# Slots' softmax turned by VectorE in 32 by 32 blocks, and read in sixteen steps of 32 rows

**Profiler page.** How to read it: one execution, slowest core, us unless ns; L and a number is a source line. 1 busy time by engine, 2 the same in 40 slices (tenths; PEclk the granted TensorE clock), 3 DMA queues, 4 the chain that set the end, 5 groups by cost and what they waited for, 6 DMA issues and landing times.

```text
span 1273.3 us, 20101 instructions
## 1 busy us (share of the span) xinstructions
PE 1251.8 (98%) x6680; PEld 1023.8 (80%) x6681; DVE 685.1 (54%) x1552; ACT 449.8 (35%) x728; POOL 87.3 (7%) x113
## 2 busy tenths in 40 slices
PE   7999999999999999999999999999999999999997
PEld 6778878877887887788788778888898788888885
DVE  5564376467437636734763773474436633552534
ACT  4653343333343424334342333212324322342332
POOL 1000000100100010010001001001010011111111
PEclk9999999999999999999999999999999999999999
DMA  5728312421531351152234113422562652543521
GB/s 170 242 90 268 133 51 70 124 85 60 155 100 50 94 171 57 50 172 83 58 104 160 50 55 97 116 67 56 193 199 68 217 185 67 182 160 104 198 62 42
DMA packets 73577, 148.55 MB, mean 117 GB/s; under 512 B 20479, under 2 KB 28671, under 8 KB 73376
## 3 DMA queue, kind: packets, MB, share of 16 engines
q1 hardware_dynamic: 63840, 124.58, 30.8%
q0 software_dynamic: 6640, 17.49, 4.0%
q10 hardware_dynamic: 3024, 5.53, 1.4%
HBM read 117.77 MB, written 34.13 MB: 119 GB/s over the span
## 4 chain that ended last, share of the span: by engine, by line
PE 93%; DVE 2%; DMA 1%; ACT 1%; SPq 1%; issue 1%; POOL 0%; ACTq 0%; DVEq 0%; POOLq 0%
PE ps_v L456 8%; PE ps_g L456 7%; PE ps_v L458 7%; PE ps_v L457 7%; PE ps_o L477 7%; PE ps_o L478 7%; PE ps_o L479 7%; PE ps_g L458 7%; PE ps_g L457 7%; PE ps_o L651 4%; PE ps_o L653 3%; PE ps_o L652 3%; PE ps_g L629 2%; PE ps_g L630 2%; PE ps_g L631 2%; PE ps_v L631 2%
## 5 line engine op out<-in xcount | busy, mean ns | idle before, releaser
L1032 DVE TENSOR_TENSOR hraw<-ps_g,hraw 128x512 f32<-128x512 f32 (+1 forms) x108 | 71.4, 661 | 196.0 <-ACT hraw L773 196.0
L456 PE MATMUL ps_g<-weights_sb 128*128 128x512 f32 (+1 forms) x432 | 169.1, 391 | 1.5 <-DVE hraw L1032 1.1
L456 PE MATMUL ps_v<-weights_sb 128*128 128x512 f32 (+1 forms) x432 | 168.5, 390 | 1.9 <-DVE hraw L1038 1.2
L781 ACT ACTIVATE h_hi<-hraw 128x512 fp32r<-128x512 f32 (+1 forms) x108 | 65.7, 608 | 289.4 <-DVE hraw L1038 271.8
L458 PE MATMUL ps_g<-weights_sb 128*128 128x512 f32 (+1 forms) x432 | 164.2, 380 | 0.0
L458 PE MATMUL ps_v<-weights_sb 128*128 128x512 f32 (+1 forms) x432 | 163.8, 379 | 0.0
L457 PE MATMUL ps_g<-weights_sb 128*128 128x512 f32 (+1 forms) x432 | 163.7, 379 | 0.0
L457 PE MATMUL ps_v<-weights_sb 128*128 128x512 f32 (+1 forms) x432 | 163.5, 378 | 0.0
L477 PE MATMUL ps_o<-weights_sb,h_hi 128*128 128x512 f32 x408 | 160.3, 393 | 0.0
L1055 DVE SCALAR_TENSOR_TENSOR product<-y,wrb 128x512 f32<-128x512 f32 x252 | 160.3, 685 | 0.0
L479 PE MATMUL ps_o<-weights_sb,h_lo 128*128 128x512 f32 x408 | 158.9, 389 | 0.0
(11 more groups left out here) (258 smaller groups left out, 1940.6 us busy)
## 6 DMA issues: line engine op xcount, KB each, us to landing
weights_sb<-wo_split SPq DMA_DIRECT2D x96, 512.0 KB, 3.6
wrb<-in_w SPq DMA_DIRECT2D x24, 512.0 KB, 5.8
xt_in<-in_x_cols SPq DMA_DIRECT2D x16, 512.0 KB, 4.0
xa<-in_x_rows SPq DMA_DIRECT2D x16, 512.0 KB, 4.6
out<-y SPq DMA_DIRECT2D x8, 1024.0 KB, 6.1
wo_split<-weights_sb SPq DMA_DIRECT2D x12, 512.0 KB, 3.6
xres<-sorted_rows POOLq DMA_DIRECT2D x21, 257.0 KB, 3.0
xr<-sorted_rows ACTq DMA_DIRECT2D x21, 257.0 KB, 2.9
```

The lines of the kernel that those rows point to most:

```text
L456: pe.matmul(ps[:, 0:w], whi, xhi, start=(k == 0), stop=False)
L781: act.activation(h_part(h_s[0], t, f), hraw[:, 0:w], ACT.Copy).then_inc(h_hi_done, 1)
L1032: dve.tensor_tensor(hraw[:, 0:w], ps_g[:, 0:w], hraw[:, 0:w], ALU.mult).then_inc(gmul, 1)
```

**Timings so far.**

| what | value |
|---|---|
| median of 3 runs | 1277.85 us (1275.26 to 1278.06) |
| the profiled execution | 1274.94 us, span 1273.3 us |
| TensorE busy | 1251.8 us, 98% |
| VectorE busy | 685.1 us, 54% |
| ScalarE busy | 449.8 us, 35% |
| the chain that ended last | PE 93%, DVE 2%, DMA 1%, ACT 1% |

**Reference program.**

```python
scores2 = scale * np.matmul(state, x.transpose(0, 1, 3, 2))
scores2 = scores2 - scores2.max(-1, keepdims=True)
a2 = np.exp(scores2)
a2 /= a2.sum(-1, keepdims=True) + 1e-09
sread = np.matmul(a2, x)
# rows x = concat([xread, sread]) -> RMS norm -> (silu(x @ w_gate) * (x @ w_val)) @ w_out
# -> routed to the experts w1, w2
```

**Change tried.** The turning of `e2` on TensorE and the copy on ScalarE are gone. VectorE turns each 32 x 32 block of `e2` in place of that, as the last step of its softmax segment, so that partitions 32j to 32j+31 of `a2` hold 32 tokens of head j for each of 16 token blocks. `xa` is laid out to match by the host (128 partitions of 16 x 64 values, from one contiguous 4 KB row each). The reading is now 16 steps of 4 matmuls; each contracts 32 tokens of one head on 32 rows and 32 columns of the array, the four heads on four diagonal tiles.

```diff
-ATT_PE = ["st", "nat", "a2t", "a1t", "srp", "xr0", "xr1"]
-ATT_ACT = ["sc", "e2", "e1", "a2", "sr", "xr0", "xr1"]
-ATT_DVE = ["m2", "n2", "m1", "sub", "eps2", "r2", "s1", "eps1", "r1", "a1", "at"]
+ATT_PE = ["st", "nat", "a1t", "srp", "xr0", "xr1"]
+ATT_ACT = ["sc", "e2", "e1", "sr", "xr0", "xr1"]
+ATT_DVE = ["m2", "n2", "m1", "sub", "eps2", "r2", "s1", "eps1", "r1", "a1", "a2", "at"]
...
-                         (("xt_in", [P, NP, S]), ("sdt", [P, NP, NS]), ("xa", [P, CH, GW]), ("sd", [P, P]))]
+                         (("xt_in", [P, NP, S]), ("sdt", [P, NP, NS]), ("xa", [P, S // NS, DH]), ("sd", [P, P]))]
...
-                elif seg == "a2t":
-                    pe.wait_ge(att_act[g], at_act(n, "e2"))
-                    for c in range(CH):
-                        last = pe.transpose(ps_c[:, c * P:(c + 1) * P], e2[:, c * P:(c + 1) * P], ident[:, :])
-                    last.then_inc(att_pe[g], 1)
...
-                    pe.wait_ge(att_act[g], at_act(n, "a2"))
-                    for c in range(CH):
+                    pe.wait_ge(att_dve[g], at_dve(n, "a2"))
+                    for b in range(S // NS):
                         for j in range(HG):
-                            last = pe.matmul(ps_c[j * NS:(j + 1) * NS, 0:DH],
-                                             a2[:, c * P + j * NS:c * P + (j + 1) * NS],
-                                             xa[:, c, j * DH:(j + 1) * DH], start=(c == 0), stop=(c == CH - 1))
+                            rows = slice(j * NS, (j + 1) * NS)
+                            last = pe.matmul(ps_c[rows, 0:DH], a2[rows, b * NS:(b + 1) * NS], xa[rows, b, :],
+                                             start=(b == 0), stop=(b == S // NS - 1))
                     last.then_inc(att_pe[g], 1)
...
-            for seg in ("xr", "a2t"):
-                for g in range(G):
-                    att(0, g, seg, together=True)
+            for g in range(G):
+                att(0, g, "xr", together=True)
...
-                elif seg == "a2t":
-                    act.wait_ge(att_pe[g], at_pe(n, "a2t"))
-                    act.activation(a2, ps_c[:, :], ACT.Copy).then_inc(att_act[g], 1)
...
                     dve.tensor_tensor(sn3, sn3, st_m[:, :].unsqueeze(2).broadcast_to([P, CH * HG, NS]),
                                       ALU.mult).then_inc(done, 1)
+
+                    dve.transpose(a2, e2).then_inc(done, 1)
...
-                    sp.dma_start(xa[:, :, :], x_rows[n, :, g * GW:(g + 1) * GW].rearrange(
-                        "(c p) k -> p c k", p=P)).then_inc(att_ldx[g], 16)
+                    sp.dma_start(xa[:, :, :], x_rows[n, g]).then_inc(att_ldx[g], 16)
...
-        'x_rows': x.transpose(0, 2, 1, 3).reshape(B, S, H * DH),
+        'x_rows': x.reshape(B, 2, 4, S // 32, 32, DH).transpose(0, 1, 2, 4, 3, 5).reshape(B, 2, 128, S // 32, DH),
```

More of the change, by code:

```diff
@@ L15 @@
 BANK = 512
-ATT_PE = ["st", "nat", "a2t", "a1t", "srp", "xr0", "xr1"]
-ATT_ACT = ["sc", "e2", "e1", "a2", "sr", "xr0", "xr1"]
-ATT_DVE = ["m2", "n2", "m1", "sub", "eps2", "r2", "s1", "eps1", "r1", "a1", "at"]
-ATT_PE_0 = ["st", "nat", "a1t", "xr0", "xr1", "a2t", "srp"]
-ATT_ACT_0 = ["sc", "e2", "e1", "xr0", "xr1", "a2", "sr"]
+ATT_PE = ["st", "nat", "a1t", "srp", "xr0", "xr1"]
+ATT_ACT = ["sc", "e2", "e1", "sr", "xr0", "xr1"]
+ATT_DVE = ["m2", "n2", "m1", "sub", "eps2", "r2", "s1", "eps1", "r1", "a1", "a2", "at"]
+ATT_PE_0 = ["st", "nat", "a1t", "xr0", "xr1", "srp"]
+ATT_ACT_0 = ["sc", "e2", "e1", "xr0", "xr1", "sr"]
 def build(nc, x_rows, x_cols, state, state_cols, w_gate, w_val, w_out, rms_g, w_skip, w_router, w1, w2, router_rows, out):
     B, H, NS, DH = state.shape
-    S = x_rows.shape[1]
+    S = x_cols.shape[2]
     D = H * DH
@@ L811, in act_program @@
             squares(0)
-            for g in range(G):
-                att(0, g, "a2t", together=True)
             weight_high(3)
```

**Estimate beforehand.** TensorE was taken to bound the kernel where the change acts: net +0.86 us a segment, times 14 = 12 us, plus about 1 us at the start, sum +13 us, giving 1291 us, range 1282 to 1304.

**Effect.** Change in run time: +1.3%.

The changed kernel takes 1294.78 us (median; 1293.76 to 1296.17) against 1277.95 us before (median of four): 16.8 us more, a ratio of 1.0132 with a 95% interval of 1.0107 to 1.0156. It is slower, and the time lies within the forecast range.

The account below looks back on a forecast made before the run.

Parts of the forecast that it names:

- its reading of the slots: TensorE's reading in each segment: 128 records instead of 32 take about 1.95 us instead of 0.65, so 1.3 us more.
- the turnings: Four turnings of a segment, removed from TensorE: they hold the chain for 0.44 us, which is saved.
- VectorE's new work: VectorE gains about 0.68 us a segment; with half its time free and an empty slot following, nothing was counted there.
- the spacing of the old records: In the reading: records start about 14 ns apart as four tiles stream together; four diagonal tiles keep that pace.
- The way in which the prediction said it could fail: In the reading: shorter 32-row steps pass faster, 128 records take what 32 took, kernel about 1272 us; chance of faster 0.05.
- ScalarE lost a copy: ScalarE loses a copy that nothing on the chain waits for; this should not reach the end.
- The mis-sized term: At the start: first group's turning delays second group's softmax about 0.7 us, two first readings add part of 2.6: about 1 us.

**Why the prediction was right.**

The prediction said that TensorE bounds the kernel where the change acts, that its reading of the slots would grow by 1.3 us while the turnings saved 0.44 us, that VectorE's new work would cost nothing behind the start, and that the kernel would take 1291 us. It takes 1294.78 us, 16.8 us more than before instead of 13.

**The main cause is the reading on TensorE.** It grew from 0.66 us to 1.99 us in each of 14 segments that stand between the MLP's matmuls, where TensorE has no time to spare (busy 748.1 of 750 us from 30 to 780 us): 1.34 us more on its timeline, 0.90 us net of the removed turnings, 12.6 us for 14. The traces agree: from the first to the last reading of the later batches the distance grew by 12.5 us, for 13 segments. The forecast was 0.86 us a segment and 12 us.

**Why 128 small matmul records take three times as long as 32.** Without the last record's own 0.22 us it is four times: 1.77 us against 0.44 us. The prediction took the spacing of the old records, 14 ns, as that of four tiles streaming at once, and kept it for tiles of 32 rows. That was right on all counts. The new records start 14 ns apart; with 128 moving columns instead of 64 in nearly every step they started 26 ns apart, and with the heads one after the other, so that neighbours share a tile and the rows they add into, 51 ns at full clock. So the moving columns of the four tiles together set the pace, and a contraction of 32 rows costs as much as one of 128: cutting 512 tokens into 16 steps instead of 4 sends four times the columns through the array. The way in which the prediction said it could fail, that a step of 32 rows passes faster because it is shorter, did not happen. The Trainium skill's page "TensorEngine Tiling (Array Packing)", section Tiling Modes, says that different tiles can run weight loads and matmuls in parallel; the 14 ns against 51 ns agree.

**VectorE's turning.** It was priced at 0.68 us by a copy of the same shape and measures 0.70 us. With the turning alone added to the kernel before, the kernel took 1.0018 times as long (1.0003 to 1.0033): its first reading started 1.3 us later and its last 1.7 us later. The claim that it costs nothing behind the start holds. That ScalarE lost a copy bought nothing, as said, was not tried by itself; but TensorE's own records already give a net loss of 0.90 us a segment, where 0.96 us was measured, so no gain is to be seen.

**The mis-sized term is the start.** The prediction allowed about 1 us there: 0.7 us of delay and a part of 2.6 us for two readings. The trace shows 5.1 us by the first reading of the second batch. Both turnings lie in the chain, 1.2 us and not 0.7; the two longer readings cost 2 us net; 0.6 us is a load that goes with the new data layout and lands later (TensorE's first use of it at 9.45 to 9.60 us in three of four such kernels, at 9.00 and 9.13 us in the two with the old layout), for a cause that stays open; and about 1.3 us is TensorE at a granted clock of 0.53 after the longer wait, which the prediction did not think of. This last part comes and goes with the execution: of three kernels with the same program up to there, two were granted 0.53 and 0.50 and one 1.00. With the first batch's two turnings moved out of the chain, the first reading came 2.7 us sooner and the clock stayed at 1.00; the total of that kernel, 1.0130 times the time before (1.0109 to 1.0150), is too uncertain to show that gain.

**The account.** The two profiled executions lie 20.9 us apart. Of these, 1.3 us at the start are the low clock, and 2.0 us behind the last reading are no more than what the clock differed by there (an estimated 3.2 us); with the old reading and the turning alone added, that part was 3.5 us longer than before, too. That leaves 17.6 us, near the 16.8 us between the medians: 3.8 us of start where 1 us was forecast, and 12.5 + 1.3 = 13.8 us of later readings where 12 us was. What the start costs in the median run alone is not settled.

**What to carry to other kernels.**

On TensorE count the columns that move through the array, not the products: cutting the contraction into shorter steps multiplies the columns. Whether more than four tiles at once would make up for it, no run here tried. To save a 0.44 us turning, 1.34 us of reading were bought, on the one engine that had no time to give. Work moved to an engine with half its time free was indeed free, except at the start, where nothing hides it.

**What the runs showed of the hardware beyond the expectation.**

- The granted clock can fall while TensorE is recorded as busy without a gap. With the heads one after the other, so that each stretch of the reading used one 32 x 32 tile, PE was busy 5.30 of 5.30 us at a clock of 1.00, then 2.20 of 2.20 us at 0.62 and the next 2.80 us at 0.50; the mean of the execution was 0.943. With four tiles at a time, the changed kernel kept 1.00 on average from 30 to 780 us.
- The same wait of 1.56 us at the start was followed by the lower clock in the changed kernel (0.53 over 3 us) and with the heads in turn (0.50), and not with the turning alone or with twice the columns (1.00). The last is the same program up to there as the first two. What tells these executions apart was not found.
- The mean granted clock also differs between executions of one program: the twelve of the kernel with the turning alone run from 1275.39 us at 0.999 to 1282.12 us at 0.993. This spread of 6.7 us is larger than the start's 5.1 us, so a single profile says little of what the start costs in the median.
